# Another order in the list of stages of a fused attention, mixing and feed-forward kernel

**Profiler page.** The page is one execution under the profiler, slowest core; times in us unless marked ns, Lnnn a source line. Parts: engine busy times, 40 slices in busy tenths (PEclk is TensorE's granted clock), DMA queues, the critical chain, the costliest instruction groups (busy, mean ns, idle before and its releaser), DMA issues.

```text
span 802.6 us, 15132 instructions
## 1 busy us (share of the span) xinstructions
PE 791.8 (99%) x6020; PEld 706.7 (88%) x6020; DVE 440.0 (55%) x832; ACT 295.0 (37%) x851; POOL 273.8 (34%) x363
## 2 busy tenths in 40 slices
...
GB/s 179 224 189 120 92 61 50 67 93 93 16 133 19 49 85 53 1 44 88 2 220 3 34 58 8 1 66 0 66 1 1 2 53 1 66 1 2 53 1 66
DMA packets 79086, 47.36 MB, mean 59 GB/s; under 512 B 60176, under 2 KB 69416, under 8 KB 79016
## 3 DMA queue, kind: packets, MB, share of 16 engines
...
...
## 4 chain that ended last, share of the span: by engine, by line
PE 89%; POOL 5%; DMA 2%; DVE 1%; ACT 1%; issue 1%; SPq 0%; DVEq 0%; POOLq 0%; ACTq 0%
PE banks L919 17%; PE banks L898 17%; PE banks L1016 13%; PE banks L1033 12%; PE banks L860 7%; PE banks L876 7%; PE banks L819 4%; PE banks L688 2%; PE banks L761 2%; PE banks L788 1%; PE banks L674 1%; PE banks L721 1%; PE banks L745 1%; PE banks L707 1%; PE banks L733 1%
## 5 line engine op out<-in xcount | busy, mean ns | idle before, releaser
L1463 DVE SCALAR_TENSOR_TENSOR hw<-banks,hw 128x512 fp32r<-128x512 f32 (+1 forms) x40 | 25.5, 638 | 143.0 <-ACT hw L1160 143.0
L898 PE MATMUL banks<-unw,w1bH 128*128 128x512 f32 (+1 forms) x320 | 90.7, 368 | 0.0
L919 PE MATMUL banks<-hw,w2bH 128*128 128x512 f32 (+1 forms) x320 | 90.7, 368 | 0.0
L1160 ACT ACTIVATE hw<-banks 128x512 fp32r<-128x512 f32 (+1 forms) x40 | 22.2, 555 | 148.7 <-PE banks L898 148.6
L1016 PE MATMUL banks<-x2H,wiL 128*128 128x288 f32 x256 | 75.4, 295 | 0.0
L1016 PE MATMUL banks<-x2L,wiH 128*128 128x288 f32 x256 | 75.4, 295 | 0.0
L1016 PE MATMUL banks<-x2H,wiH 128*128 128x288 f32 x256 | 75.4, 294 | 0.0
L1821 POOL TENSOR_TENSOR accw<-accw,rstd_bc 128x512 f32<-128x512 f32 (+1 forms) x20 | 23.2, 1184 | 130.7 <-DVE accw L1480 50.5
L898 PEld LDWEIGHTS banks<-unw,w1bH 128*128 128x128 f32 x320 | 58.1, 189 | 10.0
L919 PEld LDWEIGHTS banks<-hw,w2bH 128*128 128x128 f32 x320 | 58.0, 189 | 10.0
L898 PE MATMUL banks<-unw,w1bL 128*128 128x512 f32 (+1 forms) x160 | 58.9, 368 | 0.0
...
## 6 DMA issues: line engine op xcount, KB each, us to landing
qk_in<-in_q SPq DMA_DIRECT2D x32, 144.0 KB, 3.9
qk_in<-in_k SPq DMA_DIRECT2D x32, 144.0 KB, 3.2
...
```

The source lines that it names most:

```text
L898: last = nc.tensor.matmul(wide_bank(m)[:, width(k)], w[wp][:, t, P * m:P * m + P], unw[:, SLOT[t], xp, width(k)], start=(t == 0 and i == 0 ...
L919: last = nc.tensor.matmul(acc_bank(d)[:, width(k)], w[wp][:, m, P * d:P * d + P], h_wide(p)[:, m % 2, xp, width(k)], start=(m == 0 and i = ...
L1160: nc.scalar.activation(h_wide(p)[:, m % 2, 0, cols], wide_bank(m)[:, cols], ACT.Relu).then_inc(hwH_ok, 1)
L1463: nc.vector.scalar_tensor_tensor(h[:, m % 2, 1, cols], wide_bank(m)[:, cols], 0.0, h[:, m % 2, 0, cols].bitcast(F32), ALU.max, ALU.subtrac ...
```

**Old kernel.**

| | before |
|---|---|
| median of 3 runs | 805.23 us (805.18 to 805.32) |
| span of the profiled execution | 802.6 us |
| TensorE busy | 791.8 us (99%), 6020 matmuls |
| VectorE, ScalarE, GpSimd busy | 440.0, 295.0, 273.8 us |
| granted TensorE clock | 9 (90% or more) in each of the page's 40 slices |
| chain that ended last | TensorE 89%, GpSimd 5%, DMA 2% |
| moved by DMA | 47.36 MB, mean 59 GB/s |

**Computes.**

```python
out_d = sm_attn(q_d, k_d, v_d)                      # q, k, v averaged over 4 tokens
mask = np.abs(pos[:, None] - pos[None, :]) < 4
out_local = softmax(where(mask, scale * q @ k.T, -1e9)) @ v
x = heads_joined(np.repeat(out_d, 4, axis=2) + out_local)      # 4 x 576 x 512
u = x + real(fft(fft(x, axis=1), axis=2))
y = u + np.maximum(layernorm(u) @ w_ch1, 0) @ w_ch2            # 512 -> 2048 -> 512
h = np.maximum(y @ w_in, 0)                                    # 512 -> 1024
gate = sigmoid(conv3_over_tokens(h, conv_w))
return (h * gate) @ w_out
```

**Patch.** The list holds the same 1204 stages, and the same 14 `warm` entries with the same counts; their order is another one almost from the first entry to the last. No stage, helper, buffer or semaphore is touched. The first and the last lines of the list, and the lines around pairs 2 to 4, of the old and the new order:

```diff
-    load_q.0 load_k.0 load_c.0 warm.9 flip_q.0 keep_q.0 load_q.1 pool_q.0 warm.3 flip_k.0 keep_k.0 load_k.1 pool_k.0
-    warm.3 score.0.0 load_vg.0 load_vw.0 score.0.1 mask.0.0 top_l.0.0 score_d.0 mask.0.1 exp_l.0.0 flip_q.1 top_l.0.1
...
-    top_l.1.1 load_w1.0.0 invert.1.0 load_w1.0.1 keep_pd.0 norm_l.1.0 exp_d.1 warm.3 pooled.0 flip_q.2 pool_v.1
-    keep_up.0 keep_q.2 load_q.3 weigh.0.0 exp_l.1.1 flip_k.2 join.0.0 weigh.0.1 keep_k.2 load_k.3 score.2.0 load_vg.2
-    invert.1.1 load_w2.0.0 flip_p.1.0 join.0.1 norm_l.1.1 mask.2.0 keep_p0.1 norm_d.1 warm.1 flip_p.1.1 score.2.1
-    top_l.2.0 keep_p1.1 fold.0 pool_q.2 exp_l.2.0 flip_pd.1 pool_k.2 flip_cw mask.2.1 score_d.2 keep_pd.1 keep_cw
-    top_l.2.1 flip_q.3 invert.2.0 top_d.2 pooled.1 keep_q.3 keep_up.1 flip_k.3 pool_q.3 exp_d.2 weigh.1.0 load_k.4
-    keep_k.3 norm_l.2.0 exp_l.2.1 join.1.0 score.3.0 load_q.4 pool_v.2 pool_k.3 score.3.1 mask.3.0 score_d.3 top_l.3.0
...
-    round_w2.1.2 contract_w.1.5 var_eps split_w.1.6 root round_w2.1.3 rstd expand_w.1.7 round_w1.1.3 low_w2.1.2
-    low_w1.1.3 flip_rstd contract_w.1.6 relu_w.1.7 keep_rstd low_w2.1.3 store_rstd split_w.1.7
+    load_q.0 warm.9 load_k.0 load_vg.0 load_c.0 warm.3 flip_q.0 load_q.1 keep_q.0 pool_q.0 flip_k.0 pool_v.0
+    load_k.1 keep_k.0 pool_k.0 score.0.0 score.0.1 mask.0.0 flip_q.1 load_vg.1 mask.0.1 score_d.0 top_l.0.0
...
+    flip_q.2 pool_v.2 keep_up.0 exp_l.1.1 weigh.0.0 load_q.3 warm.2 load_w2.0.1 warm.3 keep_q.2 invert.1.1
+    warm.1 join.0.0 round_w2.0.0 norm_d.1 flip_k.2 weigh.0.1 norm_l.1.1 keep_k.2 load_vw.2 join.0.1 flip_p.1.0
+    fold.0 flip_p.1.1 keep_p0.1 score.2.0 keep_p1.1 pool_q.2 flip_pd.1 round_w2.0.1 load_k.3 pool_k.2 score.2.1
+    keep_pd.1 mask.2.0 load_vg.3 score_d.2 top_l.2.0 load_c.1 mask.2.1 flip_q.3 load_w1.0.0 top_l.2.1 pooled.1
+    load_w1.0.1 keep_q.3 top_d.2 load_c.2 keep_up.1 exp_l.2.0 pool_q.3 flip_k.3 load_w1.0.2 weigh.1.0 keep_k.3
+    pool_v.3 load_w2.0.2 flip_cw exp_d.2 load_q.4 join.1.0 score.3.0 pool_k.3 score.3.1 exp_l.2.1 load_w2.0.3
...
+    expand_w.1.6 sum.3.1 vars.3 contract_w.1.5 var_eps low_w2.1.0 root relu_w.1.6 rstd split_w.1.6 expand_w.1.7
+    flip_rstd contract_w.1.6 relu_w.1.7 split_w.1.7 keep_rstd low_w2.1.1 store_rstd load_w2.1.3 low_w2.1.2
+    round_w2.1.3 round_w1.1.3 low_w2.1.3 low_w1.1.3
```

More of the change, by code:

```diff
@@ L87 @@
 PLAN = [(name, *(int(x) for x in args)) for name, *args in (stage.split(".") for stage in """
-    load_q.0 load_k.0 load_c.0 warm.9 flip_q.0 keep_q.0 load_q.1 pool_q.0 warm.3 flip_k.0 keep_k.0 load_k.1 pool_k.0
-    warm.3 score.0.0 load_vg.0 load_vw.0 score.0.1 mask.0.0 top_l.0.0 score_d.0 mask.0.1 exp_l.0.0 flip_q.1 top_l.0.1
-    top_d.0 keep_q.1 invert.0.0 exp_l.0.1 norm_l.0.0 warm.4 flip_k.1 pool_q.1 load_k.2 keep_k.1 pool_v.0 pool_k.1
-    warm.3 score.1.0 load_q.2 exp_d.0 score.1.1 mask.1.0 load_c.1 top_l.1.0 score_d.1 invert.0.1 exp_l.1.0 load_vg.1
@@ L102 @@
[L102 to L146, removed]
@@ L147 @@
-    norm_l.10.1 flip_p.10.0 top_d.11 norm_d.10 expand.2.0 keep_p0.10 exp_d.11 fold.9 top_l.11.0 flip_p.10.1 relu.2.0
-    contract.1.7 keep_p1.10 split.2.0 exp_l.11.0 flip_pd.10 keep_acc.1 expand.2.1 keep_pd.10 mask.11.1 store_acc.1
-    invert.11.0 flip_q.12 relu.2.1 top_l.11.1 contract.2.0 keep_q.12 split.2.1 pool_v.11 exp_l.11.1 flip_k.12
-    expand.2.2 norm_l.11.0 load_vg.12 pooled.10 load_vw.11 pool_q.12 relu.2.2 split.2.2 weigh.10.0 keep_k.12
-    contract.2.1 keep_up.10 invert.11.1 join.10.0 norm_d.11 flip_p.11.0 expand.2.3 pool_v.12 contract.2.2 relu.2.3
@@ L152 @@
-    split.2.3 pool_k.12 norm_l.11.1 weigh.10.1 score.12.0 join.10.1 load_vw.12 keep_p0.11 score.12.1 fold.10
-    score_d.12 expand.2.4 top_d.12 load_k.13 mask.12.0 exp_d.12 load_vg.13 top_l.12.0 flip_p.11.1 load_q.13
-    contract.2.3 keep_p1.11 relu.2.4 split.2.4 flip_pd.11 mask.12.1 expand.2.5 fold_d.2.0 keep_pd.11 pooled.11
-    relu.2.5 weigh.11.0 contract.2.4 keep_up.11 exp_l.12.0 join.11.0 split.2.5 top_l.12.1 weigh.11.1 expand.2.6
-    join.11.1 fold.11 flip_q.13 relu.2.6 contract.2.5 keep_q.13 load_q.14 split.2.6 fold_d.2.1 flip_k.13 fold_q.2.0
@@ L157 @@
-    expand.2.7 round_u.3.0 fold_s.2 round_u.3.1 round_u.3.2 low_u.3.0 feat.2.0.0 exp_l.12.1 low_u.3.1 fold_d.2.2
-    contract.2.6 keep_cos.2.0 relu.2.7 fold_q.2.1 feat.2.1.0 round_u.3.3 feat.2.2.0 keep_cos.2.1 feat.2.0.1
-    keep_cos.2.2 low_u.3.2 feat.2.1.1 split.2.7 keep_sin.2.0 invert.12.0 feat.2.2.1 keep_sin.2.1 low_u.3.3 invert.12.1
-    seq.2.0.0 keep_sin.2.2 keep_k.13 norm_d.12 seq.2.0.1 turn.2.0 expand.3.0 keep_qs.2.0 norm_l.12.0 mix.2.0
-    norm_l.12.1 seq.2.1.0 relu.3.0 pool_v.13 flip_p.12.0 pool_k.13 seq.2.1.1 keep_p0.12 seq.2.2.0 keep_qs.2.1 mix.2.1
@@ L162 @@
-    contract.2.7 turn.2.1 pool_q.13 flip_p.12.1 keep_acc.2 seq.2.2.1 keep_p1.12 flip_pd.12 keep_qs.2.2 store_acc.2
-    mix.2.2 seq.2.3.0 keep_pd.12 load_k.14 split.3.0 seq.2.3.1 load_vg.14 load_vw.13 expand.3.1 keep_qs.2.3 mix.2.3
-    flip_q.14 relu.3.1 score.13.0 split.3.1 load_q.15 score.13.1 mask.13.0 score_d.13 keep_q.14 contract.3.0 top_d.13
-    pool_q.14 mask.13.1 exp_d.13 top_l.13.0 flip_k.14 mix_p.2.2 expand.3.2 keep_k.14 load_k.15 exp_l.13.0 top_l.13.1
-    pooled.12 invert.13.0 weigh.12.0 norm_l.13.0 score.14.0 keep_up.12 pool_v.14 relu.3.2 join.12.0 score.14.1
@@ L172 @@
-    pool_k.15 score.15.0 norm_l.14.0 relu.3.6 score.15.1 split.3.6 mask.15.0 weigh.13.1 mask.15.1 contract.3.5
-    top_l.15.0 load_vw.15 invert.14.1 exp_l.15.0 top_l.15.1 norm_l.14.1 flip_p.14.0 norm_d.14 expand.3.7 keep_p0.14
-    round_u.4.0 round_u.4.1 invert.15.0 round_u.4.2 low_u.4.0 flip_p.14.1 round_u.4.3 low_u.4.1 relu.3.7 contract.3.6
-    low_u.4.2 exp_l.15.1 join.13.1 low_u.4.3 fold.13 score_d.15 split.3.7 keep_p1.14 expand.4.0 top_d.15 exp_d.15
-    flip_pd.14 contract.3.7 relu.4.0 invert.15.1 keep_pd.14 split.4.0 pooled.14 keep_acc.3 weigh.14.0 norm_d.15
@@ L177 @@
-    expand.4.1 keep_up.14 join.14.0 norm_l.15.0 norm_l.15.1 weigh.14.1 relu.4.1 flip_p.15.0 join.14.1 contract.4.0
-    split.4.1 fold.14 keep_p0.15 flip_p.15.1 expand.4.2 keep_p1.15 flip_pd.15 relu.4.2 split.4.2 contract.4.1
-    keep_pd.15 pooled.15 fold_d.3.0 weigh.15.0 expand.4.3 keep_up.15 join.15.0 weigh.15.1 relu.4.3 split.4.3
-    contract.4.2 join.15.1 fold.15 load_w1.1.0 load_w1.1.1 expand.4.4 load_w1.1.2 load_w1.1.3 fold_d.3.1 store_acc.3
-    contract.4.3 relu.4.4 fold_q.3.0 fold_s.3 feat.3.0.0 split.4.4 feat.3.1.0 fold_d.3.2 feat.3.2.0 keep_cos.3.0
@@ L182 @@
-    keep_cos.3.1 expand.4.5 fold_q.3.1 keep_cos.3.2 feat.3.0.1 turn.3.0 feat.3.1.1 add_w1.0 keep_sin.3.0 relu.4.5
-    feat.3.2.1 keep_sin.3.1 split.4.5 seq.3.0.0 keep_sin.3.2 seq.3.0.1 add_w1.1 contract.4.4 keep_qs.3.0 mix.3.0
-    seq.3.1.0 add_w1.2 seq.3.1.1 expand.4.6 keep_qs.3.1 mix.3.1 turn.3.1 seq.3.2.0 add_w1.3 seq.3.2.1 wmeans.1.0
-    keep_qs.3.2 relu.4.6 mix.3.2 seq.3.3.0 split.4.6 mix_p.3.2 seq.3.3.1 centre_w1.1.0 contract.4.5 keep_qs.3.3
-    mix.3.3 expand.4.7 mix_p.3.3 contract.4.6 relu.4.7 load_w2.1.0 round_w.0.0 split.4.7 round_w.0.1 low_w.0.0
@@ L187 @@
-    contract.4.7 round_w.0.2 low_w.0.1 low_w.0.2 wmeans.1.1 round_w.0.3 low_w.0.3 keep_acc.4 expand_w.0.0
-    centre_w1.1.1 store_acc.4 expand_w.0.1 relu_w.0.0 split_w.0.0 centre_w1.1.2 contract_w.0.0 centre_w1.1.3
-    relu_w.0.1 round_w1.1.0 split_w.0.1 low_w1.1.0 sum.0.0 expand_w.0.2 means.0.0 relu_w.0.2 contract_w.0.1 centre.0.0
-    split_w.0.2 means.0.1 expand_w.0.3 centre.0.1 square.0 contract_w.0.2 relu_w.0.3 round_w1.1.1 split_w.0.3 sum.0.1
-    expand_w.0.4 low_w1.1.1 vars.0 relu_w.0.4 contract_w.0.3 sum.1.0 split_w.0.4 means.1.0 expand_w.0.5 means.1.1
@@ L192 @@
-    relu_w.0.5 contract_w.0.4 round_w2.1.0 split_w.0.5 centre.1.0 centre.1.1 expand_w.0.6 square.1 contract_w.0.5
-    relu_w.0.6 split_w.0.6 sum.1.1 expand_w.0.7 round_w.1.0 round_w.1.1 low_w.1.0 round_w.1.2 low_w.1.1 vars.1
-    relu_w.0.7 low_w.1.2 round_w1.1.2 split_w.0.7 contract_w.0.6 round_w.1.3 low_w1.1.2 low_w.1.3 sum.2.0 expand_w.1.0
-    means.2.0 relu_w.1.0 contract_w.0.7 centre.2.0 split_w.1.0 keep_w expand_w.1.1 store_w means.2.1 relu_w.1.1
-    load_w2.1.1 contract_w.1.0 split_w.1.1 centre.2.1 square.2 expand_w.1.2 load_w2.1.2 load_w2.1.3 round_w2.1.1
@@ L197 @@
-    contract_w.1.1 relu_w.1.2 split_w.1.2 low_w2.1.0 expand_w.1.3 sum.2.1 vars.2 relu_w.1.3 contract_w.1.2 sum.3.0
-    means.3.0 expand_w.1.4 centre.3.0 split_w.1.3 means.3.1 relu_w.1.4 contract_w.1.3 split_w.1.4 centre.3.1
-    low_w2.1.1 square.3 expand_w.1.5 contract_w.1.4 relu_w.1.5 split_w.1.5 sum.3.1 expand_w.1.6 vars.3 relu_w.1.6
-    round_w2.1.2 contract_w.1.5 var_eps split_w.1.6 root round_w2.1.3 rstd expand_w.1.7 round_w1.1.3 low_w2.1.2
-    low_w1.1.3 flip_rstd contract_w.1.6 relu_w.1.7 keep_rstd low_w2.1.3 store_rstd split_w.1.7
+    load_q.0 warm.9 load_k.0 load_vg.0 load_c.0 warm.3 flip_q.0 load_q.1 keep_q.0 pool_q.0 flip_k.0 pool_v.0
@@ new lines @@
+    load_k.1 keep_k.0 pool_k.0 score.0.0 score.0.1 mask.0.0 flip_q.1 load_vg.1 mask.0.1 score_d.0 top_l.0.0
```

(59 more changed lines are left out.)

61 lines of the change are left out of this document (52 added, 9 removed).

**Forecast.** The prediction took TensorE, busy 791.8 of 802.6 us, as the bound, with only its waits movable. From 805.2 us it added 4 for load waits and 0.9 for fillers, subtracted 2.6 given back: 807.5 us, between 799 and 815.

**After the run.** Run time went up by 2.0%.

The new order is slower: 820.77 us (median of 4, 816.80 to 826.94) against 805.22 us, a ratio of 1.0196 with a 95% interval of 1.0152 to 1.0240. The forecast was 807.5 us, between 799 and 815. The profiled execution took 816.80 us, the shortest of the four; its span is 815.0 us, 12.4 us above the old one.

The account below looks back on a forecast made before the run.

Parts of the forecast that it names:

- TensorE has the same work in both orders, so only its waits can change.: Whole kernel: same matmuls in either order, TensorE busy 791.8 of 802.6 us; a new order can move only its waiting time.
- The sum: Whole kernel: 805.2 + 4 + 0.9 - 2.6 = 807.5 us, from load waits, early fillers and time given back later.
- Waits for q and k of pairs 3 to 5 cost some 4 us, because 1.9 MB of tables and weights are pulled ahead.: First 60 us: 1.9 MB more transfer, about 8 us, makes TensorE wait for q and k, some 4 us in sum.
- The named cause: First 60 us: transform tables and third and fourth loads of w2, 1.9 MB pulled from later heads, delay q and k.
- Six more filler matmuls (three in the list, two instructions each) ahead of the first flip cost 0.9 us.: Kernel start: six more filler matmuls stand ahead of the first flip, costing about 0.9 us.
- Shorter round trips later give back 2 to 3 us.: Later in the kernel: fewer fillers and shorter round trips give back 2 to 3 us, entered as 2.6.
- The other side, 800 us, by waits that do not show as idle.: Between stages of a head: closing hidden waits while loads keep up saves 5 us; faster by over 0.2% had chance 0.38.

**Why the prediction was wrong in size and partly right in direction.**

The direction was right, the size was not: 807.5 us was forecast and 820.8 us measured, 15.6 us above the old order's 805.2. The main cause: in the new order TensorE, which bounds the kernel, is kept waiting more often between the stages of a pair of heads, and behind some of these waits its clock falls to half for some microseconds. Two shares make up the loss. About 7 us are the half clock (span x (1 - mean clock) is 3.3, 4.9, 8.2 and 15.7 us in the four runs). About 9 us are lost at full clock (spans less that share are 809.4 to 814.1 us, against 802.6 in the old order).

The share of the clock is shown from three sides. Six list entries moved, with no work added or removed, brought the new order to 813.6 us with a mean clock of 0.996 to 1.000; less the clock's share its spans are 810.7 to 811.3 us, about where they were, so nearly all of the 7.2 us that came back is clock. In the kernel that follows the new order up to 80 us and the old one from there, two runs had a clock of 0.998 and took 811.7 and 812.4 us, two had 0.986 and 0.988 and took 818.0 and 816.8 us. And 27 filler matmuls added at TensorE's waits did not make the new order slower, although they are more work: 816.9 us at 0.996 to 1.000.

The share at full clock is measured but not taken apart. With the six entries moved, in a run at full clock throughout, TensorE was idle 3.7 us longer than in the old order (14.5 us instead of 10.8) and busy 4.4 us longer for the same matmuls (796.2 us instead of 791.8), which follow each other less closely.

The steps of the prediction, one by one.

- *TensorE has the same work in both orders, so only its waits can change.* This step failed. The matmuls are the same; how long they take is not. The sum took the clock as constant, since the old profile showed it full everywhere. The missing term, about 7 us, is half of the 13.3 us by which the forecast fell short. The other half is the waits: the sum had 4 + 0.9 - 2.6 = 2.3 us for them, and about 9 us were lost at full clock. The fillers in the old list were a sign: they keep TensorE occupied between flips, and the new list has them in other places.
- *Waits for q and k of pairs 3 to 5 cost some 4 us, because 1.9 MB of tables and weights are pulled ahead.* The waits for q and k measure 1.6 us in all, 1.3 us of it for k of pair 3. The 1.9 MB did not come on top: by the rates of the first three stretches of 20 us, the DMA engines moved 11.84 MB in the first 60 us and 11.86 MB in the old order. (The 3.9 us of a load of q are the median of all 32 such loads, not the time of one alone.) The named cause fell: with four of those loads put later again the kernel took 824.7 us, and still waited 1.1 us for k of pair 3. What delayed it is the order in the issuing queue. Its load stands behind a load of v that first has to wait for TensorE to release the buffer, and whose issue takes 0.77 + 2.01 us; so k was asked for at 29.43 us, 4.3 us after the flip that frees its buffer had started (25.10 us). With six entries moved, the swap of these two loads among them, it was asked for 0.7 us after that flip (23.95 and 23.26 us), and the wait was gone.
- *Six more filler matmuls (three in the list, two instructions each) ahead of the first flip cost 0.9 us.* The first flip started 1.46 us later (6.04 us instead of 4.58), since the fillers at the very start take about 0.2 us each (24 in 5.15 us) and not the 0.14 of later ones. Moved away from where they stood, they also left two waits of 0.90 and 0.94 us open. With the two filler groups of the first flips bunched in the old order the kernel took 807.8 us, 2.8 us more.
- *Shorter round trips later give back 2 to 3 us.* Nothing came back. From the first expand to the end of the list the new order fell back from 9.3 to 12.3 us behind the old one, at full clock. The old order up to 80 us followed by the new one took 816.8 us, and the new one up to 80 us followed by the old one 814.6 us: less the share of the clock, either is about 4 us above the old order on average, though the first has a wait of 1.78 us that the seam itself makes. So the later part lost time too. Which of its waits make this up was not isolated; the waits at expand for VectorE are 1.0 and 1.1 us, where the old order has 0.4.
- *The other side, 800 us, by waits that do not show as idle.* Such waits exist, but they moved the other way: the 4.4 us of longer busy time at full clock are of this kind.

So the direction owes something to luck. It was given a chance of 0.46 only, the term that was to bring it (4 us of waits for loads) came to 1.6 us by another cause, and what did bring it was not in the sum.

The Trainium skill, "TensorE: Matmul & The Clock Gate", Part 1, says that "the default state is throttled, and activity releases the throttle". The traces agree in part. In the new order the granted clock was 0.57 from 9 to 13 us, behind two waits of 0.90 and 0.94 us. In the kernel that follows the old order up to 80 us and the new one from there it was 0.53 and 0.52 from 80 to 98 us, behind a wait of 1.78 us; but TensorE was busy in all of these 18 us, and this activity did not release it sooner. The same part of the Trainium skill says that the number of slow matmuls at a kernel's start differs between runs of the same kernel. Here it is the mean clock of whole runs that varies: the four runs of the new order have 0.981 to 0.996 and times of 827 to 817 us, in that order at the ends.

What stays open: which wait brings the half clock and which does not. The same waits of 0.90 and 0.94 us at the start were followed by it in the profiled run of the new order, and not in that of the old order with the fillers bunched. Nor is the split of the 9 us over single waits settled.
